# Merging two sorted lists with a one-input instruction, and where the pairwise maximum and GpSimd's passes stand around it

## What was changed

The round's eight maxima of the larger halves are now written in falling order of address, so that the list lies reversed in `top` and its first 17 places stand exactly 32 places before the list of the smaller halves. The merge then reads both as one tensor with an inner dimension of two and takes the minimum along it by a TENSOR_REDUCE, in place of a TENSOR_TENSOR with two inputs. GpSimd's first pass waits for VectorE's maximum, and no longer only for the scores. That maximum (`larger_halves`) stands before the strikes of the smaller halves' first round and the upper third round. The issues of the experts' gathers and scatters (`early_moves`) stand before the third subtraction of the mask, and no longer behind it.

```diff
@@ -63,7 +63,8 @@
 BIAS = 10
 UPPER = ROUNDS
 LOWER = ROUNDS // 2
-TOPS = TOPK + 1 + TOPK // 2
+MERGED = 1 + TOPK // 2
+TOPS = TOPK + MERGED
 CHAIN = GROUP * (2 * UPPER - 1 + 2 * LOWER - 1)
 RING = 3 * GROUP
 GW = E + 1
@@ -102,7 +103,7 @@
         pT_sb = sb("pT_sb", [P, KC, GROUP * P])
         oT_sb = sb("oT_sb", [P, GROUP * P])
         top = sb("top", [P, 2, GROUP, TOPS])
-        cuts = sb("cuts", [P, GROUP, TOPK // 2 + 1])
+        cuts = sb("cuts", [P, GROUP, MERGED])
         kth = sb("kth", [P, 2, GROUP])
         nmax = sb("nmax", [P, 2, GROUP])
         edge = sb("edge", [P, 2, GROUP])
@@ -1019,13 +1020,18 @@
             def half_at(g, j, low, rnd):
                 return pair[:, 2 + g % 2 if low else min(rnd, 1), j, :]
 
+            def top_at(g, j, low, rnd):
+
+                if low:
+                    return top[:, g % 2, j, TOPK + 1 + 8 * rnd:TOPK + 9 + 8 * rnd]
+                block = top[:, g % 2, j, TOPK - 8 - 8 * rnd:TOPK - 8 * rnd]
+                return bass.AP(block.tensor, block.offset + 7, [*block.ap[:-1], [-1, 8]])
+
             def best(g, j, low, rnd):
-                at = low * (TOPK + 1) + 8 * rnd
-                dve.max(top[:, g % 2, j, at:at + 8], half_at(g, j, low, rnd)).then_inc(chain, 1)
+                dve.max(top_at(g, j, low, rnd), half_at(g, j, low, rnd)).then_inc(chain, 1)
 
             def strike(g, j, low, rnd):
-                at = low * (TOPK + 1) + 8 * rnd
-                dve.match_replace(half_at(g, j, low, rnd + 1), top[:, g % 2, j, at:at + 8], half_at(g, j, low, rnd),
+                dve.match_replace(half_at(g, j, low, rnd + 1), top_at(g, j, low, rnd), half_at(g, j, low, rnd),
                                   NEG).then_inc(chain, 1)
 
             def behind(g, n):
@@ -1040,11 +1046,10 @@
 
             def merge(g, j0=0, j1=GROUP, done=0):
 
-                a = top[:, g % 2, j0:j1, TOPK // 2 - 1:TOPK]
-                step, n = a.ap[-1]
-                a = bass.AP(a.tensor, a.offset + step * (n - 1), [*a.ap[:-1], [-step, n]])
+                both = top[:, g % 2, j0:j1, 0:MERGED]
+                both = bass.AP(both.tensor, both.offset, [*both.ap, [TOPK, 2]])
                 hold(dve, chain, CHAIN * g + (done or CHAIN))
-                dve.tensor_tensor(cuts[:, j0:j1, :], a, top[:, g % 2, j0:j1, TOPK:TOPS], ALU.min).then_inc(cuts_done, 1)
+                dve.tensor_reduce(cuts[:, j0:j1, :], both, AX.X, ALU.min).then_inc(cuts_done, 1)
 
             def threshold(g, j0=0, j1=GROUP):
 
@@ -1107,6 +1112,7 @@
                     behind(g, 12)
                     for j in range(GROUP):
                         best(g, j, 0, 2)
+                    larger_halves(g + 1)
                     behind(g, 15)
                     for j in range(GROUP):
                         strike(g, j, 1, 0)
@@ -1114,7 +1120,6 @@
                     behind(g, 18)
                     for j in range(GROUP):
                         strike(g, j, 0, 2)
-                    larger_halves(g + 1)
                     behind(g, 21)
                     for j in range(GROUP):
                         best(g, j, 1, 1)
@@ -1450,10 +1455,9 @@
 
                 a, b = (x.bitcast(I32) for x in halves_at(g))
                 larger, smaller = (pair[:, at, :, :].bitcast(I32) for at in (0, 2 + g % 2))
-                hold(pool, evac, BIAS + GROUP * (g + 1))
+                hold(pool, upper_done, GROUP * (g + 1))
                 pool.tensor_tensor(smaller, a, b, ALU.add).then_inc(summed, 1)
                 hold(pool, summed, g + 1)
-                hold(pool, upper_done, GROUP * (g + 1))
                 pool.tensor_tensor(smaller, smaller, larger, ALU.subtract).then_inc(lower_done, 1)
 
             def biases(r, k):
@@ -1461,7 +1465,7 @@
                 hold(pool, chain, CHAIN * g + GROUP)
                 if not isinstance(r, int) or g > 1:
                     hold(pool, p_done, BIAS + GROUP * (g - 1))
-                pool.tensor_scalar(nmax[:, k % 2, :], top[:, k % 2, :, 0], -1.0, None, ALU.mult).then_inc(nmax_done, 1)
+                pool.tensor_scalar(nmax[:, k % 2, :], top[:, k % 2, :, TOPK - 1], -1.0, None, ALU.mult).then_inc(nmax_done, 1)
 
             def before(r, k, d):
                 return (r, k - d) if k >= d else (r - 1, GROUPS + k - d)
@@ -1491,9 +1495,9 @@
                         add_logits(*before(r, k, 2))
                     subtract(0)
                     subtract(1)
+                    early_moves(GROUPS * (r - 2) + k)
                     if not final:
                         subtract(2)
-                    early_moves(GROUPS * (r - 2) + k)
                     if GROUPS * r + k + 2 < TILES // GROUP:
                         smaller_halves(GROUPS * r + k + 2)
                     if k < GROUPS - 1:
```

## The program it belongs to

```python
# q, k, v: (4, 8, 576, 64); everything is float32
scores = scale * np.matmul(q, k.transpose(0, 1, 3, 2))
kth = np.partition(scores, -32, axis=-1)[..., -32:-31]
scores = np.where(scores >= kth, scores, -1e9)
attn = softmax(scores)                  # exp(scores - max) / (sum + 1e-9)
x = attn @ v                            # then the experts: relu(x @ w1[e]) @ w2[e]
```

## Where the time went without the edit

| what | value |
|---|---|
| time, median of 3 runs | 951.75 us |
| profiled execution: time, span | 950.36 us, 948.6 us |
| busy: PE, DVE, ACT, POOL | 776.3, 740.5, 513.2, 518.1 us |
| MAX8 L1024 | 864 times, 444 ns each |
| MATCH_REPLACE8 L1028 | 576 times, 443 ns each |
| the maximum L1039: count, mean, median, shortest | 47, 1566, 1060, 1047 ns |
| GpSimd's passes L1454, L1457 | 48 times each, 2337 and 2017 ns |
| GpSimd's subtraction in the mask L1483 | 143 times, 1411 ns |
| chain that ended last, whole span | PE 41%, DVE 27%, issue 18%, ACT 6% |

### Profiler output for the unedited kernel

The page is one execution under the profiler, slowest core; times in us unless marked ns, Lnnn a source line. Parts: engine busy times, 40 slices in busy tenths (PEclk is TensorE's granted clock), DMA queues, the critical chain, the costliest instruction groups (busy, mean ns, idle before and its releaser), DMA issues.

```text
span 948.6 us, 17046 instructions
## 1 busy us (share of the span) xinstructions
PE 776.3 (82%) x4434; PEld 416.6 (44%) x4435; DVE 740.5 (78%) x2393; ACT 513.2 (54%) x1074; POOL 518.1 (55%) x554
## 2 busy tenths in 40 slices
PE   3666777685799999766998997579998889999995
PEld 1344444444444444443444443444444444444442
DVE  7999999998989999989999999899988441110100
ACT  2766676664667677646776776477776401111110
POOL 3666676664767767547677766476776221011111
PEclk7777776866699999966999999679999999999998
DMA  3090101020147868801477678014779663755720
GB/s 126 14 406 25 52 2 52 15 89 15 61 179 297 321 237 310 343 15 60 187 299 312 248 316 325 15 60 192 273 294 353 234 237 108 306 220 203 317 78 24
DMA packets 23464, 171.19 MB, mean 180 GB/s; under 512 B 5259, under 2 KB 6539, under 8 KB 15184
## 3 DMA queue, kind: packets, MB, share of 16 engines
q10 hardware_dynamic: 6624, 96.47, 25.8%
q1 hardware_dynamic: 12912, 62.43, 17.6%
q0 software_dynamic: 3840, 11.28, 3.3%
HBM read 160.73 MB, written 10.75 MB: 181 GB/s over the span
## 4 chain that ended last, share of the span: by engine, by line
PE 41%; DVE 27%; issue 18%; ACT 6%; DMA 2%; POOL 2%; ACTq 1%; DVEq 0%; POOLq 0%; SPq 0%
DVE top L1024 13%; DVE pair L1028 9%; PE ps L573 7%; PE ps L726 7%; PE ps L731 7%; PE ps L582 7%; PE ps L476 4%; PE ps L447 4%; PE ps L437 2%; ACT p_sb L815 2%; ACT pT_sb L823 2%; DMA w_sb<-in_w 2%; POOL p_sb L1483 2%; DVE cuts L1047 1%; PE ps L566 1%
## 5 line engine op out<-in xcount | busy, mean ns | idle before, releaser
L1024 DVE MAX8 top<-pair 128x8 f32<-128x288 f32 x864 | 336.6, 444 | 0.6 <-DVE own L1272 0.3
L1028 DVE MATCH_REPLACE8 pair<-top,pair 128x288 f32<-128x288 f32 x576 | 248.5, 443 | 0.3 <-issue 0.2
L447 PE MATMUL ps<-id_sb,p_sb 128*128 128x128 f32 x720 | 127.9, 317 | 128.3 <-ACT p_sb L815 128.3
L1483 POOL TENSOR_TENSOR p_sb<-s_sb,p_sb 128x576 f32<-128x576 f32 x143 | 199.7, 1411 | 54.6 <-ACT p_sb L808 51.4
L447 PEld LDWEIGHTS ps<-id_sb,p_sb 128*128 128x128 f32 x720 | 91.8, 161 | 178.4 <-issue 177.4
L808 ACT ACTIVATE p_sb<-s_sb,edge 128x576 f32<-128x576 f32 x143 | 105.0, 766 | 84.7 <-POOL edge L1478 84.0
L1454 POOL TENSOR_TENSOR pair<-s_sb 128x864 int32<-128x864 int32 x48 | 112.2, 2337 | 61.4 <-ACT s_sb L800 61.2
L823 ACT ACTIVATE pT_sb<-ps 128x640 f32<-128x640 f32 x144 | 101.0, 701 | 76.4 <-PE ps L447 73.4
L1457 POOL TENSOR_TENSOR pair<-pair 128x864 int32<-128x864 int32 x48 | 96.8, 2017 | 66.7 <-DVE pair L1039 61.5
L437 PE MATMUL ps<-qk_sb 64*128 64x288 f32 (+1 forms) x640 | 127.6, 528 | 6.0 <-DMA qk_sb<-in_qk 4.2
L815 ACT ACTIVATE p_sb<-p_sb,nmax 128x576 f32<-128x576 f32 x144 | 110.9, 770 | 27.3 <-POOL p_sb L1483 27.2
(11 more groups left out here) (148 smaller groups left out, 773.1 us busy)
## 6 DMA issues: line engine op xcount, KB each, us to landing
w_sb<-in_w ACTq DMA_DIRECT2D x46, 2048.0 KB, 11.1
w_sb<-in_w SPq DMA_DIRECT2D x18, 2048.0 KB, 12.8
qk_sb<-in_qk SPq DMA_DIRECT2D x15, 864.0 KB, 5.8
v_sb<-in_v SPq DMA_DIRECT2D x16, 320.0 KB, 3.3
x_dram<-w_sb SPq DMA_DIRECT2D x3, 1024.0 KB, 4.8
qk_sb<-in_qk SPq DMA_DIRECT2D x2, 432.0 KB, 3.8
x_dram<-w_sb SPq DMA_DIRECT2D x1, 768.0 KB, 10.0
x_dram<-w_sb SPq DMA_DIRECT2D x6, 64.0 KB, 5.3
```

Source lines behind the costliest of these rows:

```text
L447: mm = pe.transpose(ps[:, bank + c // 4, (c % 4) * P:(c % 4 + 1) * P], p_at(n % GROUP)[:, c * P:(c + 1) * P], id_sb[:, :])
L1024: dve.max(top[:, g % 2, j, at:at + 8], half_at(g, j, low, rnd)).then_inc(chain, 1)
L1028: dve.match_replace(half_at(g, j, low, rnd + 1), top[:, g % 2, j, at:at + 8], half_at(g, j, low, rnd), NEG).then_inc(chain, 1)
L1483: pool.tensor_tensor(p_at(j)[:, 0:S], s_at((GROUP * k + j) % RING), p_at(j)[:, 0:S], ALU.subtract).then_inc(added, 1)
```

## A guess before measuring

VectorE was taken to set the pace up to about 260 us, TensorE where experts' matmuls are put between. The merge's 6 us and the maximum's 10 us made 16 us off 951.75, so 936 us, expected 923 to 948.

## Timing with the edit

Slower: a run takes 0.93% more time than it did.

The changed kernel takes 960.22 us (median of 4 runs, 959.41 to 962.19) against 951.41 us for the kernel before on the same chip (4 runs, 949.62 to 954.36): a ratio of 1.0093, 95% interval 1.0062 to 1.0123. It is slower by 0.9%, where 1.6% faster was forecast. The profiled execution took 959.84 us with a span of 958.0 us.

A forecast was written before the change was run, and what follows sets the result against it.

The forecast's parts named there:

- The step that failed: Pairwise maximum on VectorE: no longer meeting GpSimd's first pass, less 0.3 us at each subtraction met, counted as 10 us won.
- The other half of that term: Pairwise maximum: held up about 0.52 us in each of 47, or 24 us, mostly where VectorE is the limit.
- The strongest way to the other side: TensorE-heavy groups: maximum's wait for third scores adds 1.0 us over some 25 groups, 967 us; slower by over 0.3%: 0.09.
- The merge: VectorE's merge: 0.2 us at all times, about 27 us less over the program, 6 us counted because TensorE fills those stretches.
- GpSimd's passes behind the maximum: GpSimd's first pass no longer meets the maximum; the passes, 4 us in a row, still end ahead of their reader.
- The experts' DMA issues: Experts' DMA issues moved ahead of the mask's third subtraction: worth nothing that the prediction could see.

## Looking back

### Why the prediction was wrong

**The main cause.** The changed kernel was slower, 960.22 us against 951.41, because the pairwise maximum was put two places forward. In its new place VectorE reaches it before ScalarE has copied out the third tile's scores, and those scores stand behind the mask that VectorE's own previous merge releases. With the maximum alone put back the changed kernel takes 942.37 us, 0.9% less than the kernel before; with the maximum alone moved forward the kernel before takes 956.87 us. So the place costs about 18 us in the changed kernel, and the other parts together had won about 8.

**The step that failed** is the one that put the maximum, undisturbed by GpSimd's first pass and two places forward, at 10 us won. Against the time that GpSimd no longer takes it set, for the new place, only a meeting with a GpSimd subtraction, 0.3 us in each group without routing work, and in the sum it put the wait for the scores at nothing. It read from VectorE's being 98% busy that VectorE alone set the pace. In the first 13 periods (a period is the time from one merge to the next; these end at about 200 us and hold no experts' matmuls) the subtraction cost nothing, all 13 maxima took 1.06 us, but they waited 14.7 us, where none had waited before. The distance was in the trace of the kernel before: from the end of the merge the third scores took 7.5 us, in five of the 13 periods 7.9 to 8.1, and VectorE 9.2 us, and two places are six MATCH_REPLACE8, 2.57 us. From these numbers a wait of some 1.0 to 1.6 us in each period follows; 0.88 to 1.53 us were measured.

The other half of that term was too large as well. The prediction put the time for which the maximum is held up at 24 us, mostly where VectorE is the limit. It was 23.8 us above 1.06 us for each of 47, but only 7.3 us of it lay in the 13 periods; the other 16.5 us lay in later groups. With the new merge in place, ending it brought 3.5 us (945.91 to 942.37).

**The loop.** A wait alone would have cost only itself; what makes it last is that it is a round trip. From the start of the maximum VectorE has 6.07 us to the next merge (the maximum, six MATCH_REPLACE8, seven MAX8), then 0.24 us for the merge and 7.54 us until the scores are copied, then 0.14 us to start: 14.0 us, and 14.0 us is the most common period. In five of the 13 the copy came 7.9 to 8.1 us behind the merge, since TensorE's transposition on the way took 1.30 us instead of 0.74, and those periods are 14.4 to 14.9 us. Before, VectorE's own work made 13.3. Every piece moved from ahead of the wait to behind it lengthens this loop and shortens nothing. With the maximum one place forward the trip still fits: 942.52 us. Making the trip shorter gives the time back: with ScalarE's third copy ahead of the second exponential in the groups without experts alone, the 13 periods fell from 184.6 to 178.4 us and the kernel to 955.51 us.

**The strongest way to the other side** had the right mechanism: the maximum waiting longer for the third scores. It put it in the wrong stretch. It charged 1.0 us to each of 25 groups in which TensorE is full, to give 967 us; slower was given 9% in all. That 960 lies nearer to it than to the 936 forecast is luck. In those groups TensorE's matmuls fill the period: eight of them (263 to 388 us in the kernel before, from end of merge to end of merge) took 124.3 us there and 122.7 us in the changed kernel, and with the maximum put back and half of the experts' partial products left out the periods fell from 15.2 to 15.8 us to 13.2 to 13.9. The loss was where TensorE is not full: 9.2 us in the 13 periods, of 9.4 by the end of the two profiled runs. With the maximum put back the 13 periods were 13.7 us shorter than in the changed kernel, and the 33 from there to the last merge 7.1 us, 4.0 of it in the three periods in which the experts' matmuls begin (14.5 against 13.2 us).

**The merge.** The prediction said that the new merge costs about 0.2 us at all times, that its long executions lie where TensorE is full, and that only 6 us of some 27 come back. This held nearly: 243 ns, and with the new merge alone the kernel took 945.91 us against 950.70, 4.8 us less. The other time went into VectorE's wait for scores, which rose from 15.4 to 41.5 us between 100 and 700 us.

**GpSimd's passes behind the maximum.** The prediction said that the maximum is then undisturbed, which held (1054 ns with it at its old place, 1585 before, from 100 to 700 us). It said nothing of what the later passes meet in their turn. Alone, that part makes the kernel slower, 956.18 us against 949.23, because the second pass then falls on the two-input merge, which takes up to 2.0 us instead of 0.19. With the one-input merge beside it, it wins: from 945.91 us with the merge alone to 942.37 with both (and the DMA issues moved), 3.5 us. The two parts belong together. But the later passes also stand ahead of the mask's edge. With the maximum at its old place the edge began 2.0 us after the end of a merge, behind the second pass, where in the changed kernel it began after 0.8 us. The third scores then came 8.8 us and more behind the merge, which leaves 0.4 us of the margin, and in two of the 13 periods VectorE waited, 0.73 and 0.86 us. The Trainium skill, in SBUF — State Buffer, section "Summary: rules for kernel authors", says that of a GpSimd instruction that reads SBUF and a VectorE instruction with two SBUF inputs the one issued second is fully blocked until the first has finished. The traces agree as far as they show it: a merge recorded 0.29 us behind the start of GpSimd's pass ended with it, and of those recorded 0.05 to 0.09 us behind, one that took 2.00 us stands beside a pass of 2.01 us and one that took 0.19 us beside a pass of 2.14. The recorded starts don't show which of these was issued first.

**The experts' DMA issues** ahead of the third subtraction were forecast as worth nothing. With them put back the changed kernel took 959.29 us, within 1 us.

**Busy time misled.** VectorE was busy 740.5 us before and 700.1 after, and the kernel got slower. The time removed had been partly hold-ups in stretches that TensorE filled, and VectorE now waits there instead: with the new merge alone, 20.6 us of merges went and 26.1 us of waiting came. The Trainium skill, in Perfetto Trace Analysis, section "Optimization Strategy", says to find the gaps on the engine to be optimized within the regime of interest, and what blocks it there. In the 13 periods of the kernel before there was no gap ahead of the maximum to find, since the margin of 1.1 to 1.7 us lay inside busy time. It was to be read from the times at which the two sides arrive.

**What stays open.** By the end of the last of these merges the changed kernel was 11.3 us behind, 731.8 us against 720.5, and at the end of the profiled runs 9.4 us: behind that merge 1.9 us came back. No run was made for that. Whether the waits in the maximum make TensorE's slow transpositions more frequent is not shown either (see the last part).

### What to carry to other kernels

Before an instruction that waits on another engine is moved forward, measure how much earlier its data is there than the engine: here the move was free up to that margin and cost the excess beyond it in every iteration, because the data hangs on what the same engine did one iteration ago. Add up that round trip (work behind the wait, its release, the other engines' path, the start) and compare it with the period; a full engine is no sign that the loop has slack. When a hold-up between two engines is removed by reordering one of them, look at what its work meets at the new time, and try the parts of a change one by one: here two of them win 0.9% together and the third loses it twice over.

### What the runs showed of the hardware

- A VectorE TENSOR_REDUCE of 102 elements per partition took 241 to 244 ns on average in every kernel that has it, and 0.24 to 0.25 us where a pass of GpSimd ran across it, while a TENSOR_TENSOR with two inputs at the same place took 0.19 to 0.20 us undisturbed and up to 2.01 us where a pass ran. MAX8 and MATCH_REPLACE8 kept 442 to 446 ns throughout.
- A collision of two starts less than 0.1 us apart went either way: a merge recorded 0.08 us behind GpSimd's pass took 2.00 us, one recorded 0.06 us behind took 0.19 us, and GpSimd's pass 2.14 us instead of 2.01. At 0.07 us both outcomes occur.
- TensorE's clock is part of the loop. In the changed kernel a tile's five transpositions took 0.74 us at a granted clock of 1.00 (the 2.4 GHz level, 126.30 to 127.00 us) and 1.30 us at 0.50 (1.2 GHz, 140.41 to 141.70 us), and in the 13 periods without experts each of the waits of 1.40 us and more stands behind one of 1.30 us. How long TensorE stood idle just before does not decide it alone: 5.04 us stood before one of 1.30 us, and 4.22 us, in the kernel before, ahead of one of 0.74. Both durations occur in both kernels, and over the 13 periods the mean granted clock was 0.74 before and 0.72 in the changed kernel. From 260 to 390 us it was 0.98 and 0.99.
- Two ScalarE instructions exchanged, the third copy and the second exponential, won 6.4 us in the 13 periods without experts and lost 11.6 us in the rest of the attention part, so the better order differs between stretches of one kernel.
